# One fused attention, expert and mixing kernel: the mixing inputs in two halves, another order of the VectorE and GpSimd work

### What is the reference?

```python
def _moe2_ref(x, w_theta, w_tok_r, w_tok_i, w_ch):   # x: 2 batches x 768 tokens x 512
    theta = x @ w_theta
    cos_t, sin_t = (np.cos(theta), np.sin(theta))
    zr = x * cos_t
    zi = x * sin_t
    yr = np.einsum('ts,bsd->btd', w_tok_r, zr)
    yi = np.einsum('ts,bsd->btd', w_tok_i, zi)
    u = x + yr + yi
    return u + np.maximum(u @ w_ch, 0.0)

def reference(**kwargs):
    a = _attn_ref(...)             # local and summary attention, 8 heads
    x = _moe_ref(a, ...)           # 8 experts, one chosen for each token
    return _moe2_ref(x, ...)
```

### What does the change do?

The two parts of z (sine and cosine) get instructions of their own, sine first, in z_f, z_h and z_l. The sine is taken before the absolute value. A join of an x tile waits for the angle product of the tile just before it, and GpSimd's splits and joins get a written-out order. VectorE's order at the change of batch is another: U 2 and T u 0 come before M x 7, U 3 to 5 before z_f 7, and M u 0 (the o of the first second product) and T x 8 before z_l 7. The u tiles of the second batch go through three buffers in place of two, and its last one is transposed on TensorE. The copies of w_ch come before the sines and before z_l.

```diff
         order.insert(order.index(("M", "x", TPB + 1)) + 1, ("T", "u", 0))
+        moved(order, ("T", "x", TPB + 2), ("A", "lo", TPB))
...
-        moved(act_order, ("T", "x", TPB + 2), ("Z", "h", TPB))
-        moved(act_order, ("T", "u", 0), ("S", "", TPB + 1))
+        for item in (("T", "u", 0), ("T", "x", TPB + 2)):
+            moved(act_order, item, ("S", "", TPB + 1))
         for t in range(2):
             moved(dve_order, ("U", "", t), ("Z", "f", TPB))
-        for item in (("T", "x", TPB + 2), ("U", "", 2)):
-            moved(dve_order, item, ("Z", "l", TPB))
...
-        by_dma = [... if (k == "x" and j > 3) or (k == "u" and j not in (TPB, TPB + 1))]
+        by_dma = [... if (k == "x" and j > 3) or (k == "u" and j not in (TPB, TPB + 1, NT - 1))]
 # transposed, for u:
-            return (x2T_h[0], x2T_l[0]) if j > TPB and j % 2 else (uT_h, uT_l)
+            return ((uT_h, uT_l), (x2T_h[0], x2T_l[0]), (x2T_h[1], x2T_l[1]))[max(0, j - TPB) % 3]
...
         for j in range(4, NT):
-            if j not in (TPB + 1, TPB + 2):
+            if j != TPB + 2:
                 moved(dve_order, ("T", "x", j), ("Z", "f", j - 1))
...
+        moved(dve_order, ("U", "", 2), ("M", "x", TPB + 1))
+        moved(dve_order, ("T", "u", 0), ("M", "x", TPB + 1))
+        for t in range(half, TPB):
+            moved(dve_order, ("U", "", t), ("Z", "f", TPB + 1))
+        for item in (("M", "u", 0), ("T", "x", TPB + 2)):
+            moved(dve_order, item, ("Z", "l", TPB + 1))
 # GpSimd: join_words
-                before = products_before(kind, j)
+                before = products.index(("x", j - 1)) + 1 if kind == "x" else products_before(kind, j)
 # GpSimd: the order of the splits and joins
-            for k, item in enumerate(by_dma):
-                late = item in (("u", 0), ("u", TPB + 2))
-                if k and late:
-                    join_words(k - 1)
-                split_words(k)
-                if k and not late:
-                    join_words(k - 1)
-            join_words(len(by_dma) - 1)
+            for j in range(4, TPB + 2):
+                split_words("x", j)
+                join_words("x", j)
+            split_words("u", 0)
+            for t in range(4):
+                split_words("x", TPB + 2 + t)
+                join_words("u", t)
+                join_words("x", TPB + 2 + t)
+                split_words("u", t + 1)
+            join_words("u", TPB - 2)
+            split_words("u", TPB - 1)
+            join_words("u", TPB - 1)
+            split_words("u", TPB + 2)
+            for t in range(TPB + 3, NT - 1):
+                split_words("u", t)
+                join_words("u", t - 1)
+            join_words("u", NT - 2)
 # ScalarE: sines, z_copy
+                if j:
+                    act.wait_ge(z_done, 2 * j)
+                act.activation(trig[:, 1, :], ang_c[:, :], ACT.Sin).then_inc(trig_done, 1)
                 act.activation(ang_a[:, :], ang_c[:, :], ACT.Abs).then_inc(abs_done, 1)
-                if j:
-                    act.wait_ge(z_done, j)
-                act.activation(trig[:, 1, :], ang_c[:, :], ACT.Sin)
...
-                act.activation(z_h[j % 2][:, :, :], z_f[:, :, :], ACT.Copy).then_inc(zh_done, 1)
+                for n, m in enumerate((1, 0)):
+                    act.wait_ge(z_done, 2 * j + n + 1)
+                    act.activation(z_h[j % 2][:, m, :], z_f[:, m, :], ACT.Copy).then_inc(zh_done, 1)
 # VectorE: z_product, z_rest
-                dve.tensor_tensor(z_f[:, :, :], trig[:, :, :],
-                                  x2(j).unsqueeze(1).broadcast_to([P, 2, DM]), ALU.mult).then_inc(z_done, 1)
+                for n, m in enumerate((1, 0)):
+                    dve.wait_ge(trig_done, 2 * j + n + 1)
+                    dve.tensor_tensor(z_f[:, m, :], trig[:, m, :], x2(j), ALU.mult).then_inc(z_done, 1)
...
-                dve.tensor_tensor(z_l[j % 2][:, :, :], z_f[:, :, :], z_h[j % 2][:, :, :].bitcast(f32), ALU.subtract).then_inc(zl_done, 1)
+                for n, m in enumerate((1, 0)):
+                    dve.wait_ge(zh_done, 2 * j + n + 1)
+                    e = dve.tensor_tensor(z_l[j % 2][:, m, :], z_f[:, m, :], z_h[j % 2][:, m, :].bitcast(f32), ALU.subtract)
+                e.then_inc(zl_done, 1)
```

More of the change, by code:

```diff
@@ L432, in program @@
                 dve_order.append((op, kind, j))
-        moved(act_order, ("T", "x", TPB + 2), ("Z", "h", TPB))
-        moved(act_order, ("T", "u", 0), ("S", "", TPB + 1))
+        for item in (("T", "u", 0), ("T", "x", TPB + 2)):
+            moved(act_order, item, ("S", "", TPB + 1))
         for t in range(2):
             moved(dve_order, ("U", "", t), ("Z", "f", TPB))
-        for item in (("T", "x", TPB + 2), ("U", "", 2)):
-            moved(dve_order, item, ("Z", "l", TPB))
         moved(dve_order, ("T", "u", 0), ("R", "", TPB + 1))
         transposes = [(k, j) for o, k, j in order if o == "T"]
-        by_dma = [(k, j) for k, j in transposes if (k == "x" and j > 3) or (k == "u" and j not in (TPB, TPB + 1))]
+        by_dma = [(k, j) for k, j in transposes if (k == "x" and j > 3) or (k == "u" and j not in (TPB, TPB + 1, NT - 1))]
         def transposed(kind, j):
@@ L452, in turned_raw @@
                 return x2T_raw[j % 2]
-            return x2T_raw[0] if j > TPB and j % 2 else uT_raw
+            return (uT_raw, x2T_raw[0], x2T_raw[1])[max(0, j - TPB) % 3]
         def transpose_bank(kind, j):
@@ L576, in store @@
                   .then_inc(out_stored[n % 2], 16)
-            for j in range(4, TPB + 3):
+            for j in range(4, TPB + 2):
                 turn_planes("x", j)
             turn_planes("u", 0)
+            turn_planes("x", TPB + 2)
             turn_planes("u", 1)
@@ L585, in _ @@
                 turn_planes("u", n + 2)
-                turn_planes(*(("x", n + TPB + 4) if n < 2 else ("u", TPB - 1)))
-            for n in range(3, TPB):
+                if n < 2:
+                    turn_planes("x", n + TPB + 4)
+            store(3)
+            turn_planes("u", TPB - 1)
+            for n in (4, 5):
                 store(n)
@@ L590, in _ @@
             turn_planes("u", TPB + 3)
[L591 to L594, removed]
+            store(TPB)
+            turn_planes("u", TPB + 4)
+            for n in range(TPB + 1, NT - 1):
                 store(n)
@@ L747, in _, with split_words, join_words @@
                 gather(j)
-            def split_words(k):
-                kind, j = by_dma[k]
+            def split_words(kind, j):
+                k = by_dma.index((kind, j))
                 pool.wait_ge(x2_done if kind == "x" else u_done, j + 1)
                 pool.tensor_copy(half_sb[k % 2][:, :, :], x2(j).bitcast(u16).rearrange("p (c h) -> p h c", h=2)).then_inc(halves_set, 1)
-            def join_words(k):
-                kind, j = by_dma[k]
+            def join_words(kind, j):
+                k = by_dma.index((kind, j))
                 raw = turned_raw(kind, j)
                 pool.wait_ge(planes_in[k % 2], 16 * (k // 2 + 1))
-                before = products_before(kind, j)
+                before = products.index(("x", j - 1)) + 1 if kind == "x" else products_before(kind, j)
                 if before:
@@ L938, in z_copy @@
             def z_copy(j):
-                act.wait_ge(z_done, j + 1)
                 if j >= 2:
                     act.wait_ge(mixed, 2 * (j - 1))
-                act.activation(z_h[j % 2][:, :, :], z_f[:, :, :], ACT.Copy).then_inc(zh_done, 1)
+                for n, m in enumerate((1, 0)):
+                    act.wait_ge(z_done, 2 * j + n + 1)
+                    act.activation(z_h[j % 2][:, m, :], z_f[:, m, :], ACT.Copy).then_inc(zh_done, 1)
             with act.Fori(2, EARLY) as t:
@@ L992, in _ @@
                 elif op == "S":
+                    if 2 <= j < 2 + KD:
+                        act.wait_ge(wch_in, 16)
+                        act.activation(wch_h[:, j - 2, :], wch_raw[:, j - 2, :], ACT.Copy).then_inc(wch_hi, 1)
                     sines(j)
@@ L997, in _ @@
                     z_copy(j)
-                    if 2 <= j < 2 + KD:
-                        act.wait_ge(wch_in, 16)
-                        act.activation(wch_h[:, j - 2, :], wch_raw[:, j - 2, :], ACT.Copy).then_inc(wch_hi, 1)
         @block.vector
@@ L1378, in angle_rest @@
                 if j:
-                    dve.wait_ge(trig_done, j)
+                    dve.wait_ge(trig_done, 2 * j)
                 dve.tensor_scalar(ang_c[:, :], ang_r[:, :], 3.1415925, -3.1415925, ALU.min, ALU.max).then_inc(ang_ready, 1)
             def z_product(j):
-                dve.wait_ge(trig_done, j + 1)
                 dve.wait_ge(x2_done, j + 1)
@@ L1386, in z_product @@
                     dve.wait_ge(zl_done, j)
-                    dve.wait_ge(zh_done, j)
-                dve.tensor_tensor(z_f[:, :, :], trig[:, :, :],
-                                  x2(j).unsqueeze(1).broadcast_to([P, 2, DM]), ALU.mult).then_inc(z_done, 1)
```

(14 more changed lines are left out.)

### What does the profiler show before the change?

One profiled execution on the slowest core, in us unless ns is written; L12 is line 12 of the kernel. 1 busy time (PEld: TensorE's weight loads), 2 busy tenths in 40 slices (PEclk: granted clock), 3 DMA queues, 4 the chain that ended last, 5 costly groups with the idle time before them and its releaser, 6 DMA issues.

```text
span 417.6 us, 8010 instructions
## 1 busy us (share of the span) xinstructions
PE 401.5 (96%) x2709; PEld 320.4 (77%) x2710; DVE 265.0 (63%) x430; ACT 195.9 (47%) x432; POOL 122.8 (29%) x151
## 2 busy tenths in 40 slices
PE   8898999999999999999999999999999799999996
PEld 3676777468887888888888878778887588888874
DVE  4898998699827326362118595777798565655343
ACT  1697997623736436563247554444432233223111
POOL 3688851020112100111210033622243442411061
PEclk9999999999999999999999999999999899999999
DMA  8994562434989924437130035511121204200162
GB/s 287 408 386 168 185 190 82 170 115 155 368 287 396 368 107 142 159 96 281 52 99 25 2 85 195 150 27 25 25 52 25 75 25 53 75 27 25 34 154 90
DMA packets 37343, 59.22 MB, mean 142 GB/s; under 512 B 21056, under 2 KB 21440, under 8 KB 37056
## 3 DMA queue, kind: packets, MB, share of 16 engines
q1 hardware_dynamic: 33440, 48.85, 35.0%
q0 software_dynamic: 2000, 6.56, 5.3%
q10 hardware_dynamic: 1872, 3.41, 2.1%
HBM read 40.46 MB, written 13.63 MB: 130 GB/s over the span
## 4 chain that ended last, share of the span: by engine, by line
PE 69%; DVE 17%; ACT 6%; issue 3%; DMA 3%; DVEq 1%; SPq 0%; ACTq 0%; POOLq 0%
PE ps L1675 14%; PE ps L1677 14%; PE ps L1676 14%; PE ps L1822 5%; PE ps L1824 5%; PE ps L1823 5%; DVE z_f L1388 2%; DVE z_l L1396 2%; PE ps L1534 2%; PE ps L1699 2%; PE ps L1515 2%; PE ps L1505 2%; DVE ang_r L1377 2%; DMA q_all<-q_t 2%; ACT p L791 1%
## 5 line engine op out<-in xcount | busy, mean ns | idle before, releaser
L1822 PE MATMUL ps<-z_h,mix_h 128*128 128x512 f32 x144 | 56.5, 392 | 1.3 <-DVE z_l L1396 1.3
L1823 PE MATMUL ps<-z_l,mix_h 128*128 128x512 f32 x144 | 56.1, 390 | 0.0
L1824 PE MATMUL ps<-z_h,mix_l 128*128 128x512 f32 x144 | 56.1, 389 | 0.0
L1675 PE MATMUL ps<-w_h,hT_h 128*128 128x512 f32 x104 | 42.0, 404 | 0.3 <-DVE w_l L1162 0.2
L1162 DVE TENSOR_TENSOR w_l<-w_raw,w_h (+1 forms) x32 | 37.5, 1217 | 7.0 <-ACT w_h L842 7.0
L791 ACT ACTIVATE p<-s,nmax 128x120 f32<-128x120 f32 x96 | 36.5, 384 | 11.3 <-DVE nmax L1029 11.2
L1677 PE MATMUL ps<-w_l,hT_h 128*128 128x512 f32 x104 | 40.7, 391 | 0.0
L1676 PE MATMUL ps<-w_h,hT_l 128*128 128x512 f32 x104 | 40.5, 390 | 0.0
L1675 PE MATMUL ps<-w_h,xT_h 128*128 128x512 f32 x96 | 38.5, 401 | 0.0
L1677 PE MATMUL ps<-w_l,xT_h 128*128 128x512 f32 x96 | 37.4, 390 | 0.0
L1676 PE MATMUL ps<-w_h,xT_l 128*128 128x512 f32 x96 | 37.4, 390 | 0.0
(11 more groups left out here) (276 smaller groups left out, 904.5 us busy)
## 6 DMA issues: line engine op xcount, KB each, us to landing
w_raw<-w SPq DMA_DIRECT2D x32, 512.0 KB, 6.0
mix_raw<-mix SPq DMA_DIRECT2D x6, 768.0 KB, 5.7
kfull<-k_full SPq DMA_DIRECT2D x8, 400.0 KB, 6.2
q_all<-q_t SPq DMA_DIRECT2D x6, 512.0 KB, 7.6
vpad<-v_pad SPq DMA_DIRECT2D x4, 768.0 KB, 9.0
xd<-x_sb SPq DMA_DIRECT2D x12, 256.0 KB, 2.7
ys<-y_sb ACTq DMA_DIRECT2D x12, 256.0 KB
out<-o SPq DMA_DIRECT2D x11, 256.0 KB, 2.1
```

Source lines behind the costliest of these rows:

```text
L1675: pe.matmul(ps[:, bank, :], a_h[:, k, :], w_h[:, n, :], start=(k == 0), stop=False)
L1822: pe.matmul(ps[:, i, :], w_h, zh, start=(jb == 0 and m == 0), stop=False)
L1823: pe.matmul(ps[:, i, :], w_h, zl, start=False, stop=False)
L1824: mm = pe.matmul(ps[:, i, :], w_l, zh, start=False, stop=(jb == TPB - 1 and m == 1))
```

### What were the times without the change?

| what | value |
|---|---|
| device time, median of 3 | 419.9 us |
| the profiled execution, its own time | 419.37 us |
| its span in the profile | 417.6 us |
| PE busy | 401.5 us (96%) |
| DVE busy | 265.0 us (63%) |
| ACT busy | 195.9 us (47%) |
| POOL busy | 122.8 us (29%) |
| share of the chain that ended last: PE / DVE / ACT | 69% / 17% / 6% |

### What was expected?

TensorE was taken to bound the last stage, so only its few waits could be won: 4.1 + 1.0 + 0.1 = 5.2 us, less 0.5 for new waits, gave 419.9 - 4.7 = 415.2 us, range 413.4 to 418.6 us.

### Did it help?

Change in run time: -1.4%.

The changed kernel took 413.63 us, the median of four runs (412.57 to 414.73), beside 419.98 us for the kernel before (418.37 to 420.2). The ratio is 0.9857, with a 95% interval of 0.9822 to 0.9893: 1.4% faster, 6.35 us.

What follows compares the result with a forecast made beforehand.

Steps and rivals of the forecast that it cites:

- the main step: Change of batch: o and low part of x tile 8 before z_l remove pause and low clock, 2.4 + 1.7 = 4.1 us.
- The 1.7 us for the clock: Stretch after the pause at tile 8's angle product: granted clock 0.83, 10 us x 0.17 = 1.7 us more, should go.
- about 2 us before TensorE asks: Change of batch: o and the low part of x tile 8 both end near 324, about 2 us before TensorE asks.
- Waits for z_l: Three short TensorE waits, 1.3 us together, should nearly go through the halves and GpSimd's moved copies; counted 1.0 us.
- 1.25 us of z_l at 341.02 us: VectorE's z_l: its length falls from 2.02 to 1.25 us where GpSimd is idle.
- The end: Waits for turned u tiles, 1.1 us: transfer, not buffer, holds the tile before the last; four transposes cost 0.4; counted 0.1 us.
- New waits: Last stage, TensorE: 0.5 us taken off the summed gain of 5.2 us for new short waits.
- the halves: z in the last stage: halves overlap ScalarE with VectorE, helping the z_l waits nearly go; part of the 1.0 us.
- GpSimd's move: GpSimd's copies move away from z_f and z_l, helping the z_l waits nearly go; part of the 1.0 us.

### Why was the prediction right?

The forecast was 415.2 us, faster, and 413.63 us was measured: the side and the main step were right, with 4.7 us forecast and 6.35 us measured. In part that is luck: terms of the sum were off on both sides, and the main step held by a hair.

**The main cause: the pause at the change of batch and the slow clock behind it.** In the kernel before, TensorE stood still for 2.4 us at the angle product of tile 8. It waited for the o that empties the shared accumulator bank, which VectorE did only after z_f and z_l of tile 7. Behind the pause the granted clock was 0.56 over 3.9 us, and eight matmuls followed each other every 0.43 us instead of 0.227. The forecast was 2.4 + 1.7 = 4.1 us for both; from the starts of the matmuls the two were worth 2.55 + 1.66 = 4.2 us of the 5.9 us between the spans, and both are gone after the change. Moving this o alone, in the kernel before, removed the wait and the slow clock and took 3.2 us off (419.44 to 416.24 us). It is not the only way there: with o put back behind z_l in the changed kernel the wait is only 1.1 us, the clock stays at 1.00 in its profile, and it took 414.77 us. There VectorE needs 10.1 us from the start of the angle of tile 7 to the end of o, where it needed 11.9 in the kernel before, so a part of the benefit can be had by either route.

The 1.7 us for the clock is the price in the profiled execution, not in each. By their mean granted clock, 19 of 38 timed executions of the kernel before had no such stretch, and they took about 2 us less than the others. The forecast booked it as if it always came.

The forecast also saw o and the low part of x tile 8 ready about 2 us before TensorE asks. They were ready near 324 us as forecast (323.73 and 324.33), but TensorE, no longer held by the waits in front, asked at 324.46 and not at 326: 0.13 us to spare. With GpSimd's old order and waits put back, the same low part was late, and a wait of 1.1 us opened. That the pause closed wholly was in part luck.

**Waits for z_l: right in kind, sized too small.** The forecast gave 1.0 us to three short waits. They held 2.08 us when their restarts are counted (1.3 us as listed waits), and all of it went. Splitting z or moving GpSimd away each removes most of it: with z whole again 0.3 us of these waits came back, with GpSimd's old order none, with both undone 1.7 us at one place, tile 2. How large the wait at tile 2 is differs between profiles of the same instructions (0.2 us in the kernel before, 1.5 us with o alone moved), so the 1.7 us has one profile behind it. One row was misread: the forecast took 1.25 us of z_l at 341.02 us for the time with GpSimd idle. GpSimd was copying there; its split of half words, from 341.15 us, took 2.01 us where it takes 1.03 alone, so there GpSimd was held and not VectorE. The 1.25 us itself is right for an undisturbed z_l (1.23).

**The end: the step that failed.** The forecast said that the transfer and not the buffer holds the tile before the last, and counted 0.1 us. The end part alone (three buffers, the last u tile transposed on TensorE) shortened the last stretch from 17.80 to 16.82 us, and the kernel took 417.78 us beside 419.11 us. GpSimd had idled 1.03 us until a product freed the buffer, and every split and transfer behind stood in that queue. Reading the latest link (the join of that tile did wait for its transfer) hid that the transfer itself had been started late.

**New waits: sized too small.** The forecast took off 0.5 us; it was 0.88 + 0.55 = 1.4 us. The 0.88 us stands in front of the first second product, which waits until VectorE has read the angle product of tile 7 out of the bank. VectorE now makes the low part of u tile 0 before that: its last read ends 4.96 us after the product's last matmul began, 4.57 us in the kernel before. Only this 0.4 us is new; the rest did not show before because TensorE itself was held there by a wait for z_l that cost 0.9 us. The 0.55 us are at two angle products of the second batch, where o now comes just as TensorE asks, as the next paragraph shows.

**What the forecast didn't see.** It counted the halves for little and took GpSimd's move as pure gain. The move takes GpSimd away from z_l (774 ns instead of 1,087 ns for a half) but puts its copies on the angle: the second angle operation takes 1.00 instead of 0.43 us. With GpSimd's new timing and z whole the way from the start of the angle to the end of o is 12.4 us, where TensorE returns to the bank 10.7 us after the start of the angle; the kernel then waits 4.0 us for o in the second batch and takes 418.14 us. The halves bring the way to 10.7 us. So the two parts belong together: the halves pay for what GpSimd's new waits cost. In the changed kernel this way is 0.8 us longer than the 9.9 us of the kernel before and uses up all of TensorE's 10.7 us. With z in halves and GpSimd's old order and waits the kernel took 414.5 us beside 413.63 us, and their intervals overlap: that GpSimd's new order is a gain by itself is not shown.

### What carries over to other kernels?

Where one engine is busy nearly all of the time, list its few waits, follow each to what released it, and look in the releaser's queue for work that stands in front without need; price the clock behind a pause with the pause, and look at the clock of several executions, as one profile may show a slow stretch that comes only in some. Moving a helper engine's work away from one operation puts it on another: add up the whole way to the next time that the bottleneck returns, under the new overlap. When an item at the end of a queue waits for its transfer, ask what started that transfer late.

### What did the runs show of the hardware?

In the places read here, an operation of VectorE that starts during a copy of GpSimd is not slowed a little but held until about the copy's end. With z whole, GpSimd's join ran from 334.74 to 336.10 us and z_f from 334.86 to 337.11 us: 1.24 us until the join's end and about 1.0 more, where z_f takes 1.23 undisturbed. The second angle operation began at 328.57, GpSimd's join ended at 329.29, and the operation ended at 329.57. Operations that read the accumulator stayed at 0.68 to 0.69 us beside the same copies. The Trainium skill, page "SBUF — State Buffer", section "Who interferes with whom", states that VectorE and GpSimd share one pair of ports under an exclusive lock and that the later one is blocked; these numbers agree with it.

The granted clock fell behind a pause of TensorE of 2.4 us (to 0.56 and 0.55 over some 3.5 to 3.9 us, in the profiles of two kernels; matmuls every 0.43 us, the 1.2 GHz level) and did not behind pauses of 1.1, 1.7 and 2.0 us in the profiles of others (1.00 each time). It does not fall each time: by the mean clock of each timed execution, 24 of 48 executions of the two kernels with the 2.4 us pause stood at 0.996 or less, and 5 of 42 of the six kernels without it. What decides it within one kernel was not tried.

The waits for z_l at tile 2 and for a turned u tile at the end differ between profiles of kernels that have the same instructions there (0.2 and 1.5 us; 0.8 and 2.0 us). In the first case z_f and z_l overlapped a different part of GpSimd's gathers and copies; the second stays unexplained.
